# Gate scans on seven shifted copies of their rows, second exponents ahead of the first value products, and split orders at the start of the last stage

### What is the reference?

```python
for t in range(S):
    m_new = np.maximum(f_gate[:, :, t] + m, i_gate[:, :, t])
    f_stab = np.exp(f_gate[:, :, t] + m - m_new)
    i_stab = np.exp(i_gate[:, :, t] - m_new)
    m = m_new
    C = f_stab * C + i_stab * np.einsum('bhd,bhe->bhde', vt, kt)
    n = f_stab * n + i_stab * kt
    h_tilde = np.einsum('bhde,bhe->bhd', C, qt)
    denom = np.maximum(np.abs(sum(n * qt)), 1.0)
    y[:, :, t] = sigmoid(o_gate) * h_tilde / denom
```

### Which lines change?

The gates are loaded in seven copies, part by part: four copies at rows 0 to 63, shifted by one sub-chunk (64 steps), and three at rows 64 to 111. The scans run on 112 rows, and M and A of a chunk lie side by side in `MX`, so that `X_of` is a view of what the products with `place` made. The scan of M runs chunk by chunk. `place`, `put_parts` and the copy `part_x` are gone. `three_parts(1)` and `chain(1)` come ahead of the first weighting, and the second exponents ahead of the first value products. The loads come in another order, and some clearing of tiles goes to other engines. In the gated block the first `turn` and the first two `mixed` are split.

```diff
-    A = enter(att, "A", [G, S])
-    M = enter(att, "M", [G, S])
-    part_x = enter(att, "part_x", [P, 3, 3 * T])
+    MX = enter(att, "MX", [P, NC, 2 * L])
...
+    M_of = lambda rows, c0, c1: MX[rows, c0:c1, 0:L]
+    A_of = lambda rows, c0, c1: MX[rows, c0:c1, L:2 * L]
+    X_of = lambda c0, c1: MX[0:MK, c0:c1, T:2 * L]
...
-        sp.dma_start(fg[:, :], fg_d).then_inc(gates_loaded, 16)
-        sp.dma_start(ig[:, :], ig_d).then_inc(gates_loaded, 16)
-        load_rows(0)
+        def load_gates(p):
+            c0, c1 = GATE_PARTS[p]
+            for src, dst in ((fg_d, fg), (ig_d, ig)):
+                for r0, copies, late in ((0, 4, T), (BOFF, 3, 0)):
+                    a, z = max(c0 * L, late), c1 * L
+                    sp.dma_start(dst[r0:r0 + copies * G, a:z],
+                                 src[:, a - late:z - late].unsqueeze(0).broadcast_to([copies, G, z - a])).then_inc(gates_loaded[p], 16)
+        load_gates(0)
+        sp.dma_start(kr[0][:, :, :], kn[:, 0]).then_inc(rows_loaded[0], 16)
         sp.wait_ge(turned_zeroed[0], 2)
         load_turned(0)
+        load_gates(1)
+        sp.dma_start(vr[0][:, :, :], vn[:, 0]).then_inc(rows_loaded[0], 16)
         load_gate(0)
         load_rows(1)
         sp.wait_ge(turned_zeroed[1], 2)
         load_turned(1)
+        load_gates(2)
         load_gate(1)
...
         def chain(p):
...
-            dve.tensor_tensor_scan(M[:, a:z], step_in[:, a:z], A[:, a:z], M[:, a - 1:a] if p else NEG,
-                                   ALU.add, ALU.max).then_inc(m_ready, 1)
+            for c in range(c0, c1):
+                if c:
+                    dve.wait_ge(m_ready, c)
+                dve.tensor_tensor_scan(MX[rows, c, 0:L], step_in[rows, c * L:(c + 1) * L], MX[rows, c, L:2 * L],
+                                       MX[rows, c - 1, L - 1:L] if c else NEG, ALU.add, ALU.max).then_inc(m_ready, 1)
...
+        three_parts(0)
...
+        dve.memset(step_in[:, L:], 0.0).then_inc(step_padded, 1)
         chain(1)
+        three_parts(1)
         weighted(0, 0)
         weighted(0, 1)
         for c in range(NC):
             update(U * c)
-            if c == 0:
-                three_parts(1)
...
-        def put_parts(p):
...
-            for a, z, x in xs:
-                m = M[:, a * L:z * L].rearrange("g (c u t) -> g c u t", u=U, t=T)
-                for u in range(U):
-                    pe.matmul(x[:, :, 0:T], place[:, u, :], m[:, :, u, :], start=(u == 0), stop=(u == U - 1))
-                ins = pe.matmul(x[:, :, T:], place[:, 1, :], A[:, a * L:z * L].rearrange("g (c t) -> g c t", t=L), start=True, stop=True)
-            ins.then_inc(placed, 1)
...
-        put_parts(0)
         turn_weights(0)
-        pe.wait_ge(turned_loaded[0], 64)
-        scores(0, range(H // 2))
...
         exponents(MA[:, 0, :])
-        scores(0, range(H // 2, H))
+        pe.wait_ge(turned_loaded[0], 64)
+        scores(0)
...
         gains(0)
-        put_parts(1)
         turn_weights(1)
-        pe.wait_ge(w_ready, 2)
-        pe.wait_ge(p_ready, B)
-        products(0)
         pe.wait_ge(ma_ready, 6)
         exponents(MA[:, 1, :])
+        pe.wait_ge(w_ready, 2)
+        pe.wait_ge(p_ready, B)
+        products(0)
         scores(1)
         carries(0, (St[0], St[1]))
-        put_parts(2)
         turn_weights(2)
...
-                if b == 0 and q == 1:
+                if b == 0 and q == 0:
                     pe.wait_ge(tokb_taken, tokb_n(NCK - 1, TPC - 1) + 4)
-                    turn(NCK - 1, 0, x2c)
+                    turn(NCK - 1, 0, x2c, (0, 1))
+                if b == 0 and q == 1:
+                    turn(NCK - 1, 0, x2c, (2,))
...
-            for q in range(NS):
+            for rows_of_v in (range(NC - 1), range(NC - 1, NC)):
+                for q in range(2):
+                    mixed(b, q, rows_of_v)
+            for q in range(2, NS):
                 mixed(b, q)
```

More of the change, by code:

```diff
@@ L100, in build @@
     rden = [enter(att, f"rden{j}", [P, G]) for j in range(2)]
[L101 to L104, removed]
-    A = enter(att, "A", [G, S])
-    step_in = enter(att, "step_in", [G, S])
-    M = enter(att, "M", [G, S])
-    part_x = enter(att, "part_x", [P, 3, 3 * T])
+    ig = enter(att, "ig", [P, S])
+    fg = enter(att, "fg", [P, S])
+    keep = enter(att, "keep", [P, S])
+    F = enter(att, "F", [P, S])
+    step_in = enter(att, "step_in", [P, S])
+    MX = enter(att, "MX", [P, NC, 2 * L])
     part_h = enter(att, "part_h", [P, 3, 3 * T], BF16)
@@ L114, in build @@
     mask2 = enter(att, "mask2", [P, 1])
[L115 to L121, removed]
+    inb = enter(att, "inb", [P, B])
+    selb = enter(att, "selb", [P, P])
+    hmatch = enter(att, "hmatch", [P, H])
+    m_in = enter(att, "m_in", [P, NSUB])
+    dec = enter(att, "dec", [P, NSUB])
+    decm = enter(att, "decm", [P, NSUB, H])
     kr = [enter(att, f"kr{j}", [P, B, CH]) for j in range(2)]
@@ L182, in build @@
     late.close()
-    gates_loaded = sem("gates_loaded")
+    gates_loaded = [sem(f"gates_loaded{p}") for p in range(3)]
     turned_loaded = [sem(f"turned_loaded{j}") for j in range(2)]
@@ L201, in build @@
     gates_padded = sem("gates_padded")
-    place_zeroed = sem("place_zeroed")
+    step_padded = sem("step_padded")
     sel1_ready = sem("sel1_ready")
@@ L207, in build @@
     masks_ready = sem("masks_ready")
-    place_set = sem("place_set")
     marks_ready = sem("marks_ready")
@@ L221, in build @@
     decm_ready = sem("decm_ready")
-    placed = sem("placed")
     w_turned = sem("w_turned")
-    part_kept = sem("part_kept")
     part_h_ready = sem("part_h_ready")
@@ L291, in build, with weight_bank @@
     state = lambda n: St[n % 4]
+    PADDED = 6
     GATE_PARTS = ((0, 1), (1, 3), (3, NC))
     PART_OF = [p for p, (c0, c1) in enumerate(GATE_PARTS) for c in range(c0, c1)]
-    def part_banks(p):
-        c0, c1 = GATE_PARTS[p]
[L297 to L303, removed]
+    GR = slice(BOFF, BOFF + G)
+    M_of = lambda rows, c0, c1: MX[rows, c0:c1, 0:L]
+    A_of = lambda rows, c0, c1: MX[rows, c0:c1, L:2 * L]
+    X_of = lambda c0, c1: MX[0:MK, c0:c1, T:2 * L]
+    chunks_of = lambda t, rows, c0, c1: t[rows, c0 * L:c1 * L].rearrange("p (c l) -> p c l", l=L)
+    by_sub = lambda ap: ap.rearrange("p c (u t) -> p c u t", t=T)
+    def weight_bank(p):
+        c0, c1 = GATE_PARTS[p]
+        return bank(EX if p == 2 else HD, 1)[:, 0:3 * G * (c1 - c0)]
     TOK_HI = {1: (0, 1), 2: (2, 3), 3: (4, 5)}
@@ L493, in _ @@
                            base=0, pattern=[[-1, P]], channel_multiplier=1).then_inc(ident_step, 1)
-        pool.memset(kt[0][:, :, :], 0.0).then_inc(turned_zeroed[0], 1)
         pool.memset(sel[0:MK, :, :], 0.0).then_inc(sel_zeroed, 1)
+        pool.memset(masks, 0.0).then_inc(mask_step, 1)
+        pool.wait_ge(mask_step, 1)
+        pool.affine_select(out=masks, in_=masks, compare_op=ALU.is_ge, fill=NEG,
+                           base=0, pattern=[[0, G], [1, T]], channel_multiplier=-1).then_inc(mask_step, 1)
         def w_args(p):
@@ L498, in w_args @@
             n0, n1 = U * c0, U * c1
[L499 to L505, removed]
+            a = max(c0, 1)
@@ new lines, in w_args @@
+            of_chunks = lambda t: t[GR, n0:n1].rearrange("g (c u) -> g c u", u=U)
+            sub = lambda t: by_sub(chunks_of(t, GR, c0, c1))
+            ends_of = lambda ap: by_sub(ap)[:, :, :, T - 1:T].rearrange("g c u o -> g c (u o)")
+            wide = lambda ap: ap.unsqueeze(3).broadcast_to([G, c1 - c0, U, T])
+            m_end = ends_of(M_of(GR, c0, c1))
+            if p == 1:
+                pool.wait_ge(ks_ready, 1)
+            if p == 2:
+                pool.wait_ge(decayed, 1)
@@ new lines, in w_args @@
+            pool.wait_ge(m_ready, c1)
+            if c1 > a:
+                pool.tensor_tensor(m_in[GR, U * a:n1:U].unsqueeze(2), M_of(GR, a - 1, c1 - 1)[:, :, L - 1:L],
+                                   chunks_of(F, GR, a - 1, c1 - 1)[:, :, L - 1:L], ALU.add)
+            pool.tensor_tensor(m_in[GR, n0 + 1:n1:U].unsqueeze(2), M_of(GR, c0, c1)[:, :, T - 1:T],
+                               chunks_of(F, GR, c0, c1)[:, :, T - 1:T], ALU.add).then_inc(m_in_ready, 1)
+            pool.tensor_tensor(sub(ig), by_sub(A_of(GR, c0, c1)), wide(m_end), ALU.subtract).then_inc(w0_arg, 1)
@@ L506, in w_args @@
             if p == 0:
-                pool.wait_ge(gates_padded, 4)
+                pool.wait_ge(gates_padded, PADDED)
             pool.wait_ge(m_in_ready, p + 1)
-            pool.tensor_tensor(dec[:, n0:n1].unsqueeze(2), m_in[:, n0:n1].unsqueeze(2), last(M, n0, n1), ALU.subtract).then_inc(dec_ready, 1)
-            pool.tensor_tensor(sub(fg), wide(m_in[:, n0:n1].unsqueeze(2)), sub(M), ALU.subtract).then_inc(w1_arg, 1)
+            pool.tensor_tensor(of_chunks(dec), of_chunks(m_in), m_end, ALU.subtract).then_inc(dec_ready, 1)
@@ L511, in w_args @@
+            pool.tensor_tensor(sub(fg), wide(of_chunks(m_in)), by_sub(M_of(GR, c0, c1)), ALU.subtract).then_inc(w1_arg, 1)
```

(101 more changed lines are left out.)

### What did one profiled run look like?

How to read it: one execution, slowest core, us unless ns; L and a number is a source line. 1 busy time by engine, 2 the same in 40 slices (tenths; PEclk the granted TensorE clock), 3 DMA queues, 4 the chain that set the end, 5 groups by cost and what they waited for, 6 DMA issues and landing times.

```text
span 354.9 us, 8187 instructions
## 1 busy us (share of the span) xinstructions
PE 332.5 (94%) x3384; PEld 318.6 (90%) x3384; DVE 174.1 (49%) x355; ACT 138.2 (39%) x252; POOL 142.8 (40%) x172
## 2 busy tenths in 40 slices
PE   3798788699999999999999999989989999999996
PEld 2687677699999999999999999978889998899996
DVE  8686756555533334233422432049973247953332
ACT  8335455835442123213311334138941027941110
POOL 7545586949680041005000105614863133832330
PEclk9965568899999999999999999999999999999999
DMA  6869759420432002000200000400000100010002
GB/s 172 254 190 322 205 140 200 137 81 2 148 121 59 2 0 89 0 0 0 89 0 0 0 2 4 160 0 1 2 0 2 56 0 3 0 56 2 0 20 92
DMA packets 11547, 23.16 MB, mean 65 GB/s; under 512 B 1184, under 2 KB 7072, under 8 KB 11520
## 3 DMA queue, kind: packets, MB, share of 16 engines
q1 hardware_dynamic: 11520, 22.78, 22.3%
HBM read 20.81 MB, written 1.97 MB: 64 GB/s over the span
## 4 chain that ended last, share of the span: by engine, by line
PE 72%; ACT 6%; issue 2%; DVE 2%; POOL 2%; POOLq 0%; ACTq 0%
PE expo L1149 15%; PE score L1149 11%; PE head L1149 6%; PE head L1400 4%; PE head L1398 4%; PE head L1399 4%; PE gain L1149 2%; PE gain L1353 2%; PE expo L1450 2%; PE expo L1449 2%; PE expo L1448 2%; PE score L1400 2%; PE score L1398 2%; PE score L1399 2%; PE gain L1448 2%
## 5 line engine op out<-in xcount | busy, mean ns | idle before, releaser
L629 POOL COPY X<-x2c 128x960 f32<-128x960 f32 x4 | 4.0, 988 | 82.3 <-DVE x2c L1062 82.3
L804 ACT ACTIVATE hidh<-expo 128x384 fp32r<-128x384 f32 x32 | 15.7, 492 | 45.0 <-PE expo L1149 45.0
L1149 PE MATMUL expo<-uh,ch1h 128*128 128x384 f32 x96 | 32.7, 340 | 0.0
L1149 PE MATMUL expo<-ul,ch1h 128*128 128x384 f32 x96 | 32.1, 335 | 0.0
L1032 DVE SCALAR_TENSOR_TENSOR hidl<-expo,hidh 128x384 fp32r<-128x384 f32 x32 | 17.8, 558 | 26.5 <-ACT hidh L804 26.5
L1398 PE MATMUL head<-ch2h,hidh 128*128 128x320 f32 x96 | 30.2, 314 | 0.0
L1400 PE MATMUL head<-ch2h,hidl 128*128 128x320 f32 x96 | 29.7, 309 | 0.0
L1399 PE MATMUL head<-ch2l,hidh 128*128 128x320 f32 x96 | 29.6, 309 | 0.0
L656 POOL TENSOR_TENSOR gtl<-tmp,gth 128x384 fp32r<-128x384 f32 x14 | 14.6, 1042 | 30.5 <-ACT gth L871 30.5
L871 ACT ACTIVATE gth<-tmp 128x384 fp32r<-128x384 f32 x14 | 7.3, 525 | 39.1 <-DVE tmp L1112 39.1
L1149 PE MATMUL expo<-uh,ch1l 128*128 128x384 f32 x64 | 21.4, 334 | 0.0
(11 more groups left out here) (309 smaller groups left out, 1062.0 us busy)
## 6 DMA issues: line engine op xcount, KB each, us to landing
stage<-w_sgT_dram SPq DMA_DIRECT2D x3, 768.0 KB, 4.5
kr<-kn_dram SPq DMA_DIRECT2D x6, 320.0 KB, 4.7
vr<-vn_dram SPq DMA_DIRECT2D x6, 320.0 KB, 6.7
kt<-kT_dram SPq DMA_DIRECT2D x12, 160.0 KB
qt<-qT_dram SPq DMA_DIRECT2D x12, 160.0 KB
X<-on_dram SPq DMA_DIRECT2D x6, 320.0 KB, 7.3
stage<-w_ch_dram SPq DMA_DIRECT2D x3, 640.0 KB, 4.3
out_dram<-yo SPq DMA_DIRECT2D x12, 160.0 KB, 1.8
```

Source lines behind the costliest of these rows:

```text
L804: act.activation(hidh[:, f, :], WIDE[wide_n(0, f) % 3][:, 0:CK], ACT.Relu).then_inc(hi_ready, 1)
L1149: ins = pe.matmul(bank, a, x, start=(n == 0), stop=(n == len(terms) - 1))
```

### How fast was the old version?

| | before |
|---|---|
| median of 3 runs | 353.87 us (351.95 to 356.74) |
| the profiled execution, its time | 356.76 us |
| the profiled execution, its span | 354.9 us |
| TensorE busy | 332.5 us (94%) |
| VectorE busy | 174.1 us (49%) |
| ScalarE busy | 138.2 us (39%) |
| GpSimd busy | 142.8 us (40%) |
| mean granted TensorE clock | 0.952 |

### What was predicted before the run?

The prediction saw a start of short chained steps, then matrix work almost without pause, shortened only by an earlier start or removed waits. Its terms gave 353.87 - 2.3 - 0.4 - 1.8 = 349.4 us, range 346.0 to 352.8 us.

### What happened to the run time?

The edit cost 1.6% of the run time.

The changed kernel takes 359.71 us (median of 4 runs, 358.14 to 362.20); the kernel before, on the same chip, 355.31 us (median of 4 runs, 351.95 to 357.57). The ratio is 1.0155, with a 95% interval of 1.0093 to 1.0217: slower, though whether by more than 2% is open, where 349.4 us was forecast. Ratios leave out the executions that count as slow, and the traced one of the kernel before, 356.76 us, is such, while that of the changed kernel, 362.20 us, is its longest, so that the two traces differ by 5.4 us where the medians differ by 4.4 us.

What follows compares the result with a forecast made beforehand.

Steps and rivals of the forecast that it cites:

- The removed placing products: Attention start: products of 1.1 and 1.7 us leave the matrix engine's path; 2.3 us of 2.8 was to be left.
- the earlier scan: Attention start: was to give the second exponents' parts, now ahead of the value products, the earlier end they need; no own size.
- The queries behind one row tile fewer: Attention start: first queries queue behind less, so part of the 2.68 us wait goes; 0.4 us after added gate packets, later scans.
- The last stage: Waits of 1.2 us (last low half) and 1.0 us (behind transposes) covered by other tile work; 1.8 us of 2.2.
- The way to the other side: First chunk: gate loads and later value rows cost VectorE and GpSimd 3 us, loop keeps it; 356 us, no own chance.

### Why was the prediction wrong?

**The main cause is the shape of the new gate loads.** Each reads the 16 gate rows as 4 or 3 blocks into 64 or 48 rows of a tile. With the same bytes, order and number of loads, but 64 or 48 single rows on the reading side, the kernel took 353.83 us instead of 359.71 us; with distinct rows in memory but again 4 or 3 blocks of 16, 361.75 us. The loads in blocks are slow to issue (0.56 to 0.80 us each, 0.47 to 0.60 as single rows) and late to land: VectorE's three scans waited 9.4 us for them, 2.6 us with single rows and not at all before. The second scan started 5.1 us later than before and the third 7.6 us, and with them the third chunk's exponents 7.1 us.

The Trainium skill, page "DMA: Bandwidth & Descriptors", section "Rules for kernel authors", states that an outermost dimension below 16, such as a leading broadcast of a few copies, confines a transfer to at most that many of the 16 DMA engines. By that rule these loads run on 4 and 3 engines. The runs agree in effect, 361.75 us against 353.83 us for the two shapes, and the share of 0.09 while such loads stand alone fits.

The trace names no engine, but it records each time that a load's landing raises its semaphore. For the second gate part, four loads, that is 64 times with single rows, 16 a load, and 18 times with blocks, whether the rows repeat or not. In the changed kernel four of the 18 come in step with the issues, from 6.79 to 8.96 us, and 14, which is 4 + 3 + 4 + 3, from 10.56 to 15.10 us. Other loads seem to stand behind these: of the 16 landings of the first value rows, 12 came by 12.28 us and the last four at 12.95, 14.84, 15.75 and 16.64 us; with single rows all 16 came from 10.96 to 12.35 us. That the four late ones share the gate loads' engines is not shown.

**The removed placing products were to give 2.3 us of 2.8. This step failed.** These TensorE products spread the scans' results over 112 rows, 1.1 us for the second part of the gates and 1.7 us for the third. The prediction took their time on TensorE as time on the path, and it took the needed earlier end of the second exponents' parts as given by "the earlier scan"; its sum had no term for the gate loads that this scan now waits for. The products did go. But the second scan started 5.1 us later, not earlier, and TensorE waited 3.74 us for scaled keys behind late value rows, and 0.83 and 3.92 us for what hangs on the scans. That TensorE was busy 4.9 us less does not measure the products: with only the last stage changed, and the products in place, one execution was busy 328.3 us, 4.2 us less than the one of the kernel before.

Even with quick loads the products' removal paid nothing that could be seen. The kernel with single-row loads and the kernel with only the last stage changed share the last stage and differ by the change in the attention. They took 353.83 and 354.78 us (medians of 10 runs), with ratios to the kernel before of 1.0021 (0.9963 to 1.0079) and 1.0011 (0.9961 to 1.0062). By these ratios the attention's change is worth 0.4 us more time, with some 2.7 us to either side (an estimate from the two intervals), where 2.7 us less was forecast. With single rows the second exponents started at 19.62 us, and in two traces with the products in place at 19.97 and 19.41 us. TensorE had waited 2.02 us for what hangs on the second scan, and that scan 2.07 us for its load. When the second gate part was put ahead of keys and queries, the scan started 2 us earlier, and the queries, the value rows and the third part came in too late in its stead. That the loads as a whole set this front is argued from these waits and from the DMA share, 1.00 from 10 to 20 us in that order and 0.95 and 0.89 in the two halves of this stretch without the move; it was not tried with fewer bytes. Two other causes are open: VectorE's longer chain ahead of the first weighting, which started at 18.55 us instead of 14.92 us and was not tried alone, and stops of TensorE for which the profile names no cause, 4.7 us in the first 45 us with single rows and 5.1 us with only the last stage changed.

**The queries behind one row tile fewer were to give 0.4 us. The size came near by luck.** The wait of 2.68 us went, but not because the queries came earlier: by the record of the semaphore, the last piece of the first keys and queries landed at 11.38 us instead of 10.73 us, and TensorE turned to the scores only at 12.59 us, behind the first exponents. The scores ended at 14.58 us instead of 14.77 us, a smaller difference than between executions of the same attention code: with only the last stage changed they ended at 14.00 us. And the term had nothing behind it: the gains waited for the value rows, and putting these rows back alone left the kernel at 360.4 us, since the next wait, for the second scan, took over.

**The last stage was to give 1.8 us of 2.2.** In the traces the mechanism was right and the size too small: from the last residual of the channel mixing to the end it is 121.5 us instead of 124.0, 2.5 us less, and 121.5 us again with this part alone. Both waits, 1.2 and 1.0 us, went whole, and 0.3 us more. The times do not confirm it: with this part alone the kernel took 354.78 us, a ratio of 1.0011, and the interval's lower end of 0.9961 leaves 1.4 us less at most. The 124.0 us is from one execution, and what the part is worth in the whole kernel is open.

**The way to the other side that was named was the one that came.** In it the sevenfold gate loads and the later value rows put VectorE and GpSimd 3 us behind, the loop keeps that, and the kernel takes 356 us. It had the gate loads right, and also the loop that keeps what is lost (7.1 us at the third chunk, 7.9 us at the end of the channel mixing). The value rows alone were not the cause, and 3 us was too little: how few bytes per microsecond such a load moves had no row in the kernel before, which loads the gates as 16 single rows.

### What carries over to other kernels?

A load that makes copies by a leading broadcast is to be priced as another kind of load, not by its bytes: let its reading side be many single rows, here by copies laid out in memory before the kernel starts. Copying on TensorE, as in the kernel before, cost nothing here that the times show. Work taken off the busiest engine shortens only a stretch in which that engine has its inputs ready; ask first whether the data of the next step will be there. And a gain of the size of the run-to-run spread can be seen in a stretch of the trace (landmark to end, the same in each kernel with it) before the total shows it; until the times agree, it is shown for that stretch only.

### What did the runs show of the hardware?

Two loads that move the same bytes into the same rows differ by the form of the reading side alone: issued in 1.59 and 1.35 us a pair against 1.19 and 1.10 us, and the second gate part ready at 15.2 to 15.3 us against 11.9 us. The four loads of a part raised their semaphore 18 times against 64. Reading the same rows again and again cost nothing more that the runs show: with distinct rows in blocks the second scan started at 15.33 us, with repeated rows at 15.19 us.
